# Lots, blends, projections and values in other slots, two projection banks, and the query tiles of an expert in the order 0, 5, 1, 4, 2, 3

### What does this kernel compute?

```python
# 1. attention among tokens of equal LSH bucket, B=2, H=8, S=768, D=64
mask = q_bucket[:, :, :, None] == k_bucket[:, :, None, :]
scores = np.where(mask, scale * (q @ k.T), -1e9)
x = softmax(scores) @ v                       # then to (B, S, 512)
# 2. four causal attention experts of width 64, two of them chosen for each token
for e in range(4):
    q, k, v = x @ wq[e], x @ wk[e], x @ wv[e]
    ye = causal_softmax(scale * (q @ k.T)) @ v @ wo[e]
    out += gate[..., e] * ye                  # gate: softmax over the two largest of x @ w_gate
# 3. channel mix; x_prev is x moved by one token
xk = mu_k * x + (1 - mu_k) * x_prev
xr = mu_r * x + (1 - mu_r) * x_prev
out = sigmoid(xr @ w_r) * (np.maximum(xk @ w_k, 0) ** 2 @ w_v)   # w_k 512x1024, w_v 1024x512, w_r 512x512
```

### What was edited?

The order of the six query tiles of an expert was 0 to 5 and becomes 0, 5, 1, 4, 2, 3. The two halves of a projection, which shared the bank `side`, go to `side` and `mixed`; `mixed` is also the bank of the weighings. Value tiles 3 to 5 of the first sequence move into step 0, the gate gets slots of its own, and the weighings and stores of the first half move by one or two slots. Five lots leave the last scoring step for the last expert step; the blends are two slots earlier; the first two groups of the mix's first product, instead of one, are made in the experts' block, the first of them ahead of the output tiles. In the mix, the four blends for the gates come at groups 0 to 3 rather than 1, 3, 5, 7, the lots of `w_v` later, and all their low parts on VectorE instead of GpSimd. At the end of attention the splits of x and of the expert weights are some slots earlier.

```diff
         def k_bank(f):
-            return score[f % 4 // 2][:, f % 2, 0:HALF]
+            return score[f % 2][:, f % 4 // 2, 0:HALF]
...
-            X_AT, W_AT = {4: (0, 1), 5: (2, 3)}, {6: [0], 7: [1], 8: [2]}
+            X_AT, W_AT = {2: (0, 1), 3: (2, 3)}, {0: [0], 4: [1], 5: [2]}
...
-            WEIGH = {2: [(0, j) for j in range(HT)], 8: [(1, j) for j in range(HT)], 10: [(1, j) for j in range(HT, NT)]}
-            WEIGH_FIRST = {False: (2, 8), True: (0, 2)}
-            WEIGH_LAST = {0: [(0, j) for j in range(HT)], 2: [(1, j) for j in range(HT)], 3: [(1, j) for j in range(HT, NT)]}
+            WEIGH = {4: [(0, j) for j in range(HT)], 8: [(1, j) for j in range(HT)], 10: [(1, j) for j in range(HT, NT)]}
+            WEIGH_FIRST = {False: (4, 8), True: (1, 2)}
+            WEIGH_LAST = {1: [(0, j) for j in range(HT)], 2: [(1, j) for j in range(HT)], 3: [(1, j) for j in range(HT, NT)]}
+
+            ORDER = (0, 5, 1, 4, 2, 3)
+
+            def tile_of(s):
+
+                return ORDER[s % NT]
...
-                return () if g < 1 else (5, 6) if g == LAST else (5, SLOTS - 1)
+                return () if g < 1 else (5, 6) if g == LAST else (6, SLOTS - 1)
...
-            WO_AT = {(0, 2): 0, (0, 3): 1}
-            LOT_AT = {**{(LAST - 1, 3 + n): n for n in range(LOT_R)}, **{(LAST, 8 + n): LOT_R + n for n in range(DC)}}
-            NOW_AT = {**{(LAST - 1, 8 + c): c for c in range(DC)}}
-            BLEND_AT = {(g, s + 1): c for (g, s), c in NOW_AT.items() if s + 1 < SLOTS}
-            BLEND_AT[LAST, 0] = DC - 1
+            GATE_AT = {(0, 7): 0, (2, 10): 1}
+            WO_AT = {(0, 4): 0, (0, 9): 1}
+            LOT_AT = {(LAST - 1, 3): 0, (LAST - 1, 4): 1, (LAST - 1, 5): 2, (LAST - 1, 11): 3,
+                      **{(LAST, 7 + n): 4 + n for n in range(LOT_V - 4)}}
+            NOW_AT = {(LAST - 1, NT + c): c for c in range(DC)}
+            BLEND_AT = {(g, s + 1): c for (g, s), c in NOW_AT.items()}
+
+            proj_bank = [side, mixed]
...
-                free = [s for s in slots(g) if s % NT < 4 and s < SLOTS]
+                free = [s for s in slots(g) if tile_of(s) < 4 and s < SLOTS]
                 if g == -1:
-                    return dict(zip(slots(g), V))
+                    return dict(zip(slots(g), V[:HT]))
+                if g == 0:
+                    return dict(zip(free[1:], V[HT:]))
...
-                return score[0][:, 0, :] if (g, half) == (LAST, 1) else mixed
+                return score[1][:, 0, :] if (g, half) == (LAST, 1) else mixed
...
-                    if chunks[0] == 0:
+                    if n == 0:
                         wait_side(g, ("T", h, n))
+                    else:
+                        wait_mixed(g, s)
...
-                        ins = product(side[:, 0:HALF], [(wqk_h[:, c, e, :], wqk_l[:, c, e, :], x_h[:, c, off(n)], x_l[:, c, off(n)])],
+                        ins = product(proj_bank[n][:, 0:HALF], [(wqk_h[:, c, e, :], wqk_l[:, c, e, :], x_h[:, c, off(n)], x_l[:, c, off(n)])],
...
-                        pe.wait_ge(e_pT_act, c_turn_by[0](q, SLOTS - 1))
+                        pe.wait_ge(e_pT_act, c_turn_by[0](g, 0))
...
+                def early_group(f):
+
+                    w = slice(f * P, (f + 1) * P)
+                    pe.wait_ge(split_lo, f + 1)
+                    for c in range(DC):
+                        pe.wait_ge(mix_lo, c + 1)
+                        ins = product(k_bank(f), [(wk_h[:, c, w], wk_l[:, c, w], m_h00[:, c, :], m_l00[:, c, :])],
+                                      first=c == 0, last=c == DC - 1)
+                    ins.then_inc(k_filled, 1)
...
-                pe.wait_ge(split_lo, 1)
-                for c in range(DC):
-                    pe.wait_ge(mix_lo, c + 1)
-                    ins = product(k_bank(0), [(wk_h[:, c, 0:P], wk_l[:, c, 0:P], m_h00[:, c, :], m_l00[:, c, :])],
-                                  first=c == 0, last=c == DC - 1)
-                ins.then_inc(k_filled, 1)
+                        if (g, s) == (LAST, store_at(LAST)[0]):
+                            early_group(0)
+
+                early_group(1)
...
-            LOT_PACE = [12, 13, 13, 14, 14, 15, 15, 16, 17, 18, 19, LOTS]
-            MIX_R_AT = (1, 3, 5, 7)
+            LOT_PACE = [12, 12, 12, 12, 12, 13, 14, 15, 16, LOTS, LOTS, LOTS]
+            MIX_R_AT = (0, 1, 2, 3)
...
                     ahead = [m for m in mix_list(0) if m[0] == 1]
-                    return got + [("mix", m) for m in ahead[3 * (t - 2):3 * (t - 1)] if t >= 2]
+                    return got + [("mix", m) for m in ahead[3 * (t - OT):3 * (t - OT + 1)] if t >= OT]
...
-                        if (p, f) == (0, 0):
+                        if (p, f) in ((0, 0), (0, 1)):
                             continue
...
                 def split_lot(n):
-                    if n < LOT_POOL:
-                        hi_, lo_ = lot_parts(n)
-                        dve.wait_ge(split_hi, n + 1)
-                        dve.tensor_tensor(lo_, lot_raw(n), hi_.bitcast(F32), ALU.subtract).then_inc(split_lo, 1)
+                    hi_, lo_ = lot_parts(n)
+                    dve.wait_ge(split_hi, n + 1)
+                    dve.tensor_tensor(lo_, lot_raw(n), hi_.bitcast(F32), ALU.subtract).then_inc(split_lo, 1)
```

More of the change, by code:

```diff
@@ L142, in lsh_moe_channel_mix @@
         MH = DC * HALF
-        early = sbw("early", [P, 2 * MH + DC * DM], F32R)
+        early = sbw("early", [P, 3 * MH + S], F32R)
         wr_l = [early[:, at:at + DM] for at in (MH, MH + DM, MH + 2 * DM, 3 * MH)]
@@ L724, in step @@
                             split_lo_part(p, s // NT, i)
+                        if s == 0 and mixes_in(p):
+                            invert(p, 1, i)
+                        if s == NT and scores_in(p):
+                            invert(p, 0, i)
                         if p == PAIRS:
@@ L731, in step @@
                                 weight_lo(n)
[L732 to L735, removed]
                 def weight_lo(n):
@@ L780, in lsh_moe_channel_mix @@
             e_kk = [early[:, h * MH + S:h * MH + 2 * S] for h in range(2)]
-            e_lo = [early[:, 2 * MH + h * 3 * HALF:2 * MH + h * 3 * HALF + S] for h in range(2)]
+            e_lo = [early[:, (2 + h) * MH:(2 + h) * MH + S] for h in range(2)]
             e_prob = [sb(f"e_prob{n}", [P, S], F32) for n in range(2)]
@@ L812, in lsh_moe_channel_mix @@
             x_lo = sem("x_lo")
+            x_lo_last = sem("x_lo_last")
             spare_filled = sem("spare_filled")
@@ L876, in turned_tile @@
                 return (g, s) if e_scores_in(g) and s < SLOTS else None
-            WO_AT = {(0, 2): 0, (0, 3): 1}
-            LOT_AT = {**{(LAST - 1, 3 + n): n for n in range(LOT_R)}, **{(LAST, 8 + n): LOT_R + n for n in range(DC)}}
-            NOW_AT = {**{(LAST - 1, 8 + c): c for c in range(DC)}}
-            BLEND_AT = {(g, s + 1): c for (g, s), c in NOW_AT.items() if s + 1 < SLOTS}
-            BLEND_AT[LAST, 0] = DC - 1
+            GATE_AT = {(0, 7): 0, (2, 10): 1}
[5 more added lines that the diff above has]
+            proj_bank = [side, mixed]
             def halves(s):
-                return range(1 if s % NT < HT else 2)
+                return range(1 if tile_of(s) < HT else 2)
             def sides_of(g):
@@ L927, in lsh_moe_channel_mix @@
             c_prep = per_pair(lambda g: [c[1:] for c in sides_of(g) if c[0] == "T"])
+            before_slot = {(g, projects(g, s)[1:3]): s for g in E_STEPS for s in slots(g) if projects(g, s)}
             c_slot = per_pair(lambda g: list(range(SLOTS)) if e_scores_in(g) else [])
@@ L946, in mix_bank @@
             def mix_bank(g, half):
-                return score[0][:, 0, :] if (g, half) == (LAST, 1) else mixed
+                return score[1][:, 0, :] if (g, half) == (LAST, 1) else mixed
             def turned_to(g, s, a):
                 q, u = turned_tile(g, s)
-                h, t = divmod(u, NT)
+                h, t = u // NT, tile_of(u)
                 n = min(HT, t + 1 - a * HT)
@@ L1017, in _ @@
                     if g % 2 == 1 and g + 1 < LAST:
-                        for c in range(DC):
+                        for c in range(DC - 1):
                             pool.wait_ge(x_hi, c_x(g, c))
@@ L1035, in wait_side @@
                 def wait_side(g, c):
-                    b = before(c_side, g, c)
+                    b = before(c_side, g, c, like=lambda _, x: x[0] == "R" or x[2] == 0)
                     if b and b[1][0] == "T":
@@ L1041, in wait_side, with wait_mixed @@
                         pe.wait_ge(e_rinv_b_ready, c_half(b[0], b[1][1]))
+                def wait_mixed(g, s):
+                    kept = [c for c in c_prep.order if c[1][1] == 1 and (c[0], before_slot[c]) < (g, s)]
+                    if kept:
+                        pe.wait_ge(e_lo_done, c_prep(*kept[-1]))
+                    stored = [(f, n) for f in E_STEPS for n, u in enumerate(store_at(f)) if (f, u) < (g, s)]
+                    if stored:
```

(48 more changed lines are left out.)

3 lines of the change are left out of this document (removed).

### What does the profiler show before the change?

One profiled execution on the slowest core, in us unless ns is written; L12 is line 12 of the kernel. 1 busy time (PEld: TensorE's weight loads), 2 busy tenths in 40 slices (PEclk: granted clock), 3 DMA queues, 4 the chain that ended last, 5 costly groups with the idle time before them and its releaser, 6 DMA issues. The chain is left out here.

```text
span 590.7 us, 9787 instructions
## 1 busy us (share of the span) xinstructions
PE 551.5 (93%) x3328; PEld 439.9 (74%) x3328; DVE 380.5 (64%) x781; ACT 342.8 (58%) x733; POOL 43.2 (7%) x57
## 2 busy tenths in 40 slices
PE   7899999999999999797989999868968999999997
PEld 6667777767767776496768977637947998988986
DVE  2787777777777775524554364655758796694472
ACT  2787788887778887425765555642633670550420
POOL 2000000000000001000131001010321000000000
PEclk9999999999999999899999999879979999999999
DMA  6654545353535450222322423312110101000001
GB/s 172 163 153 115 138 107 154 83 158 78 158 98 138 106 149 2 74 54 53 77 52 50 109 55 72 89 37 71 38 35 0 55 0 37 18 2 36 19 1 53
DMA packets 25619, 45.18 MB, mean 76 GB/s; under 512 B 4080, under 2 KB 11760, under 8 KB 25456
## 3 DMA queue, kind: packets, MB, share of 16 engines
q1 hardware_dynamic: 25184, 43.94, 28.4%
q10 hardware_dynamic: 400, 0.79, 0.5%
HBM read 17.97 MB, written 4.72 MB: 38 GB/s over the span
## 5 line engine op out<-in xcount | busy, mean ns | idle before, releaser
L702 DVE TENSOR_REDUCE smin<-score 128x1 f32<-128x768 f32 x96 | 91.9, 957 | 42.0 <-PE score L524 37.4
L617 ACT ACTIVATE prob<-score,sbias,ssc 128x768 f32<-128x768 f32 x96 | 95.5, 994 | 12.3 <-DVE sbias L705 9.6
L631 ACT COPY probT<-turned 128x384 f32<-128x384 f32 x144 | 63.9, 478 | 36.7 <-PE turned L536 36.6
L536 PE MATMUL turned<-ident,prob 128*128 128x128 f32 x576 | 78.7, 272 | 0.7 <-ACT probT L631 0.6
L523 PE MATMUL score<-arena 128*128 128x384 f32 x192 | 74.1, 386 | 3.4 <-ACT prob L617 3.1
L536 PEld LDWEIGHTS turned<-ident,prob 128*128 128x128 f32 x576 | 68.4, 140 | 5.4 <-issue 1.7
L556 PE MATMUL mixed<-probT,v_nat 128*64 128x384 f32 x360 | 68.0, 499 | 0.0
L524 PE MATMUL score<-arena 128*128 128x384 f32 x192 | 64.8, 337 | 0.0
L523 PEld LDWEIGHTS score<-arena 128*128 128x128 f32 x192 | 36.0, 188 | 30.1 <-issue 25.2
L1585 ACT ACTIVATE relu<-score 128x384 f32<-128x384 f32 x32 | 15.6, 488 | 47.3 <-PE score L1512 39.2
L1214 ACT ACTIVATE e_prob<-score,e_smin 128x128 f32<-128x128 f32 (+5 forms) x48 | 30.6, 637 | 18.7 <-DVE e_smin L1314 17.9
(11 more groups left out here) (159 smaller groups left out, 1081.0 us busy)
## 6 DMA issues: line engine op xcount, KB each, us to landing
arena<-arena SPq DMA_DIRECT2D x45, 192.0 KB, 3.3
arena<-early SPq DMA_DIRECT2D x32, 192.0 KB, 3.5
early<-early SPq DMA_DIRECT2D x32, 192.0 KB, 3.0
qk<-in_qT_dram SPq DMA_DIRECT2D x16, 192.0 KB, 3.4
v_nat<-in_v_dram SPq DMA_DIRECT2D x8, 384.0 KB, 3.2
out_dram<-res SPq DMA_DIRECT2D x12, 256.0 KB, 2.0
qk<-in_kT_dram SPq DMA_DIRECT2D x15, 192.0 KB, 3.7
mlp_raw<-in_w_k_dram SPq DMA_DIRECT2D x8, 256.0 KB, 3.3
```

The source lines that it names most:

```text
L536: ins = pe.transpose(turned[half][:, j * P:(j + 1) * P], prob[s % 2][:, half, j * P:(j + 1) * P], ident[:, :])
L617: act.activation(prob[s % 2][:, :, :], score[s % 2][:, :, 0:HALF], ACT.Exp, bias=sbias[:, s % 2, :], scale=ssc[:, s % 2, :], accum_out=ssu ...
L631: act.copy(*turned_copy(p, s, half)).then_inc(probT_act, 1)
L702: dve.tensor_reduce(smin[:, b, :], score[b][:, :, 0:HALF], AX.XY, ALU.min).then_inc(min_ready, 1)
```

### What were the times without the change?

| | |
|---|---|
| time, median of 3 | 592.78 us (590.51 to 593.88) |
| profiled execution: its time, its span | 592.52 us, 590.7 us |
| TensorE busy | 551.5 us, 93% of the span |
| VectorE busy | 380.5 us, 64% |
| ScalarE busy | 342.8 us, 58% |
| GpSimd busy | 43.2 us, 7% |
| mean granted clock of TensorE | 0.982 |

### Did it help?

| | before | changed |
|---|---|---|
| time, median (lowest to highest) | 592.59 us (590.51 to 593.88) | 583.81 us (581.99 to 586.18) |
| span of the profiled execution | 590.7 us | 582.9 us |
| mean granted clock of TensorE | 0.982 | 0.984 |

The account below looks back on a forecast made before the run. The prediction took chains between engines, more than TensorE's arithmetic, to bound the kernel where the change acts. It summed 4 + 4 + 1 + 6 = 15 us, less 1 us, to 579 us, range 569 to 589 us.

Parts of the forecast that it names:

- The mix: Head of the mix: blends for the gates end some 7 us sooner, the 5.7 us wait goes; credited with 6 us.
- The exponentials of the gates: In the mix after the eighth group: the gate banks wait for ScalarE's exponentials, named as the next wait; no size given.
- The lots on VectorE: In the mix: four lots enter VectorE's way to the first result, about 3 us, 0.74 us for 512 columns.
- The end of attention: End of attention: the earlier splits give 1 us.
- The experts: Expert steps: 4 us from the last scoring step and 4 us from tile order and second projection bank.
- less 1 us for the lots: Last expert step: 1 us taken off the sum for lots now on VectorE there.
- Fewer lots and earlier blends in the last scoring step: Last scoring step: five of eight lots leave, blends start two slots earlier; removes 4 us of idle time and slow clock.
- The hole at the end of the step: Last scoring step, 384:392: TensorE busy 3.1 of 8 us, clock then 0.57; idle and slow time there to shrink 4 us.
- The order and the second projection bank: Three and a half expert steps: exp and matmul even out, 3.0 us of named waits go; 4 us together.
- The forecast's way to a slower kernel: Twelve to sixteen subtractions on busy VectorE and the shared mixed bank lengthen chains about 10 us: 598 us; slower given 0.04.

### Why the direction was right and the sum was put together wrongly

The kernel took 583.81 us against 592.59; 579 us, about 14 us less, had been forecast as a sum over the mix, the end of attention and the experts.

**The cause of the gain.** It lies outside the experts: about 7 us come from the order of VectorE's work in the mix (blends for the gates earlier, lots of `w_v` and blends for the second half later, the lots' low parts on VectorE), and about 4 us from the earlier splits at the end of attention. With the mix's part alone the kernel took 584.49 us against 591.51 (ratio 0.9891), with the end of attention alone 587.67 us (0.9948), with both and the experts untouched 581.63 us against 592.0 (0.9842). The whole change, with its rearranged experts, took 583.81 us against 592.59 (0.9857). The rearranged experts gave some of this back: in the traces, where single events repeat more closely than times, the first square of the mix comes at 412.29 us in the changed kernel and at 409.41 us with the end of attention changed alone, 2.9 us sooner.

**The mix: 6 us forecast, 7.0 us measured with it alone.** The forecast was that the blends for the gates would come sooner, that TensorE's wait of 5.7 us and the slow group of 5.47 us behind it would go, and that the first result would then leave VectorE sooner because three blends of the second half no longer stand ahead of it. This mechanism was right. Counted from the mix's first square, the last blend for the gates was done after 8.8 instead of 20.0 us, and the first result left VectorE after 31.3 instead of 43.5 us. The exponentials of the gates, forecast as the next wait behind the eighth group, held nothing up there; such a wait, of 2.4 us, stands in the second half. The way from the first square of the first half to that of the second fell from 53.9 to 46.9 us, and to 47.3 us with the mix's part alone. The earlier blends by themselves gave only 2.5 us (589.04 us): TensorE then waited 4.8 us for the first result, behind the three blends. How the other 4.5 us divide among the later lots, their change of engine and the later blends was not run.

**The lots on VectorE: a cost of 3 us forecast for four of them, and no cost shown against GpSimd.** It was reckoned as VectorE's own time, as if the lots had cost VectorE nothing on GpSimd; in fact all eight stand ahead of the first result. With all eight low parts back on GpSimd the kernel took 585.79 us, no better. GpSimd's subtraction takes 1.29 us, and a VectorE square beside it lasts 1.36 instead of 0.55 us, so a lot on GpSimd that met a square took 0.8 us of VectorE, where its own subtraction takes 0.69 us. That was so for three of the eight, and the way from VectorE's first square to the end of that half's squares grew by 1.65 us; the other five ran beside scalings and reciprocals and made no difference. The Trainium skill, SBUF — State Buffer, section "Who interferes with whom", says that a VectorE instruction with two SBUF inputs contends with a GpSimd instruction that reads SBUF, and that the order of issue decides which of the two blocks. The trace agrees: GpSimd started first, at 422.00 us, and was done at 423.29; the square began at 422.35 and ended at 423.71. TensorE's waits for the exponentials of the gates rose from one of 2.4 us to two of 4.0 us together. Relieving VectorE could not have won much in any case: in the changed kernel TensorE is busy for 44.8 of the 46.9 us between the first squares, and its waits for a blend, a result and an exponential up to the gates of the second half add up to 4.5 us (1.8, 0.3 and 2.4). Whether a true relief would win these was not shown, as the only one tried was none.

**The end of attention: 1 us forecast, 3.8 us measured.** This term was right in kind and much too small. Before, TensorE waited 2.0 us for its first projection and then did it in 3.88 us at a lower granted clock; without the wait it took 2.38 us. With this alone the experts' exponentials came 4.0 us and the mix 4.6 to 5.0 us earlier.

**The experts: 8 us forecast, less 1 us for the lots; they cost.** This is the step that failed. Against the same kernel with the experts of before, whose mix begins at 409.39 us, the changed one stood 3.6 us behind at the end of step 0, 4.7 us at the start of step 3, 1.4 us at its end and 2.9 us at the first square of the mix. Four things went into it.
- Fewer lots and earlier blends in the last scoring step were to give 4 us. That step did shrink, from 34.8 to 31.5 us between its first and last exponential, 3.3 us. It shrank nearly as much with the tiles in their old order (31.8 us), so this was not the order; the lots and blends are the likely cause, but they were not run without the second bank and the moved weighings. And it did not come from where it was forecast. The hole at the end of the step, TensorE busy 0.5 of 4 us with the clock at 0.50 behind it, stayed. What went was 1.7 us of idle time and a slow stretch further ahead: TensorE did the step's 166 matmuls in 25.6 instead of 27.2 us, at a mean granted clock of 1.00 instead of 0.93. That the size came near is in part luck. Of the eight lots, moreover, four left the step and one moved to its last slot, where the forecast had five leave.
- The order and the second projection bank were to give 4 us over the steps. With the order put back the kernel took 583.84 against 583.81 us. The 3.0 us of waits before projections that the bank was to remove did go, and no time was won by it: other waits took their place, before turns 7.2 us in eleven waits where there had been 6.9 us in six, and before scores 3.5 where 3.1. In part there was nothing to win: from 318 to 352 us TensorE was busy for 34.0 of 34.0 us before. Steps 1 and 2 take longer, not shorter: from the first exponential of step 1 to that of step 3 the changed kernel takes 66.9 us (288.50 to 355.37) and the one before 65.4 us (289.90 to 355.29). The old order gives 66.9 us too, and so do the value tiles put back, so these 1.5 us come from something else; the second bank, the gate's slots and the moved weighings were not tried alone.
- The value tiles moved into step 0 were not in the sum at all, and they were the largest loss found. Ahead of step 0 they had hidden the transfer of the first operands, as TensorE had work until it was there. Without them TensorE waited 3.2 us for it, did the next projection in 3.54 us instead of 2.35 us, and had the tiles' work to do in step 0 after all. With them back the kernel took 580.86 us, ratio 0.9819, and the last exponential of step 0 came 2.1 us sooner. The other 1.5 us of step 0's loss stayed, and their cause is open. Step 0 and the two steps behind it ate the whole gain of attention's end: at the first exponential of step 3 the changed kernel stood at 355.37 us and the one before at 355.29 us.
- A second group of the first product was made ahead of the mix, 2.26 us of TensorE. In the mix it wins almost nothing: the way between the first squares is 46.9 us with two such groups and 47.3 us with one. TensorE is busy for 44.8 us of it with two and for 46.5 us with one, and waits for the difference, 1.8 instead of 0.8 us for a blend and 0.3 us for a result. From the last exponential to the mix's first square the changed kernel takes 25.4 us and the one with the experts of before 23.9 us. That this is the second group's time is argued and was not run alone.

**What was given back last.** From the first square of the second half to the first product of the third half the changed kernel took 38.1 us, the one before 37.2 us: TensorE waits 1.8 us for a blend and 2.4 us for an exponential, and the gates' first twelve matmuls take 4.38 us. In the kernel with the value tiles back they took 3.06 us behind the same wait of 2.4 us, and the stretch 36.7 us; with the order put back they took 3.01 us. So 1.3 of the 3.8 us between the spans of the changed kernel (582.9 us) and of the one with the value tiles back (579.1 us) is the granted clock behind a wait, and 2.5 us stand at the first square of the mix already. Nothing in the change aimed at this group, and each kernel was profiled once, so these 1.3 us may be chance: other executions of the changed kernel itself had spans of 580.2 to 584.4 us.

**What was luck.** The forecast of 579 us, from 569 to 589, covers the 583.81 us because two terms outside the experts were too small, by 1 us and by nearly 3 us, while the experts, credited with 7 us, cost some. The forecast's way to a slower kernel, about 10 us of longer chains through the subtractions packed onto VectorE, had two slips: 10 us on top of 592.8 make 603 and not 598 us, and the eight subtractions of the mix cost nothing against GpSimd.

### What carries over to other kernels?

A filler that looks movable may be what hides a transfer: before a tile is moved away from the front of a stage, look at what TensorE waits for next when it is gone. Sum gains by stage, and ask of each wait that a change removes what the engine will wait for next: here 3.0 us of waits before projections went and others took their place. Work taken from TensorE in the mix came back as waits for VectorE, so ask also what the freed engine depends on. Small moves at the seams of the stages (here the slots of splits, blends and lots) brought all of the gain.

### What did the runs show of the hardware?

- A GpSimd subtraction of 128x512 took 1.29 us, and a VectorE square of 128x384 that met it 1.36 instead of 0.55 us. The same subtraction on VectorE took 0.69 us. Moving eight of them to the idle engine relieved nothing (585.79 against 583.81 us).
- Five such subtractions beside VectorE's scalings and reciprocals stretched two scalings of 128x512 from 0.42 to 1.11 and 1.13 us, and left the reciprocals at 3.35 us.
- A short wait can cost TensorE more than its length: after the 2.0 us wait at the end of attention the granted clock was 0.65 in the next window and twelve matmuls took 3.88 instead of 2.38 us; after 2.4 us the gates' twelve took 4.38 us in one kernel and 3.06 us in another, against 2.72 us for twelve of the matmuls behind them (24 in 5.44 us). The same wait was followed by 1.7 or by 0.3 us of slowness.
- The ends of single steps repeated to some tenths of a us between kernels that share them (66.9 us for steps 1 and 2 in both orders), while the times of whole runs had intervals of plus or minus 1.5 to 3 us. What was worth 2 us could be read only from the traces.
